# The gate's normalising rounds inside VectorE's first expert, shorter mask building, and two VectorE jobs moved to other steps

**Trace summary.** The page is one execution under the profiler, slowest core; times in us unless marked ns, Lnnn a source line. Parts: engine busy times, 40 slices in busy tenths (PEclk is TensorE's granted clock), DMA queues, the critical chain, the costliest instruction groups (busy, mean ns, idle before and its releaser), DMA issues.

```text
span 2381.2 us, 49884 instructions
## 1 busy us (share of the span) xinstructions
PE 2230.3 (94%) x21222; PEld 1395.2 (59%) x21222; DVE 974.5 (41%) x1619; ACT 716.4 (30%) x1388; POOL 470.3 (20%) x550
## 2 busy tenths in 40 slices
PE   3589999999999979996999999999999999999999
PEld 2477777777777845553555555555555555555555
DVE  6766666666665322321232222222223322222222
ACT  3555555555555411110111111111111111111111
POOL 6334444433443325443000000000000000000000
PEclk9699999999999989998999999999999999999999
DMA  2211111101100210010000001001001000000000
GB/s 85 75 22 22 22 22 22 22 16 22 22 15 6 108 54 0 0 53 0 0 27 26 0 0 53 0 0 53 0 0 53 0 0 0 0 0 0 27 26 26
DMA packets 92632, 52.46 MB, mean 22 GB/s; under 512 B 75696, under 2 KB 89008, under 8 KB 92112
## 3 DMA queue, kind: packets, MB, share of 16 engines
q1 hardware_dynamic: 89632, 44.14, 6.5%
q10 hardware_dynamic: 2864, 6.30, 0.7%
HBM read 45.72 MB, written 4.72 MB: 21 GB/s over the span
## 4 chain that ended last, share of the span: by engine, by line
PE 79%; issue 8%; POOL 6%; DVE 5%; ACT 2%; POOLq 0%; DMA 0%; DVEq 0%; SPq 0%
PE pC L685 13%; PE pP L672 13%; PE pZ L672 13%; PE pM L588 7%; PE pM L602 7%; PE pA L685 7%; PE pB L685 7%; PE pP L449 2%; POOL sums L835 2%; PE pP L434 2%; PE pC L418 1%; DVE ad L1117 1%; PE pZ L453 1%; DVE IP L1130 1%; POOL psum L826 1%
## 5 line engine op out<-in xcount | busy, mean ns | idle before, releaser
L672 PE MATMUL pP<-x,wf 128*128 x1728 | 408.1, 382 | 31.8 <-DVE h L1274 31.6
L1033 ACT ACTIVATE h<-pP 128x512 f16<-128x512 f32 x192 | 114.7, 597 | 973.4 <-PE pP L672 973.4
L672 PE MATMUL pZ<-x,wf 128*128 x1728 | 405.2, 380 | 0.0
L685 PE MATMUL pC<-wf,h 128*128 128x384 f16 x2304 | 382.2, 326 | 0.0
L685 PEld LDWEIGHTS pC<-wf,h 128*128 128x128 f16 x2304 | 225.4, 98 | 149.0
L672 PEld LDWEIGHTS pP<-x,wf 128*128 128x128 f16 x1728 | 169.7, 98 | 233.2 <-DVE h L1274 32.5
L672 PEld LDWEIGHTS pZ<-x,wf 128*128 128x128 f16 x1728 | 169.4, 98 | 205.2 <-issue 2.2
L1274 DVE SCALAR_TENSOR_TENSOR h<-pP,h 128x512 f16<-128x512 f32 x192 | 132.8, 691 | 280.4 <-ACT h L1033 280.4
L1274 DVE SCALAR_TENSOR_TENSOR h<-pZ,h 128x512 f16<-128x512 f32 x192 | 132.8, 691 | 238.4 <-ACT h L1033 238.4
L588 PE MATMUL pM<-x,wf 128*128 128x256 f16 x1728 | 223.9, 277 | 5.8 <-DVE g L1191 5.5
L602 PE MATMUL pM<-h,wf 128*128 128x256 f16 x1728 | 215.4, 274 | 0.6 <-DVE g L1191 0.6
(11 more groups left out here) (179 smaller groups left out, 2404.5 us busy)
## 6 DMA issues: line engine op xcount, KB each, us to landing
stage<-in_moe_w SPq DMA_DIRECT2D x16, 1536.0 KB, 10.0
k_in<-in_k SPq DMA_DIRECT2D x24, 192.0 KB, 3.7
x<-in_q SPq DMA_DIRECT2D x24, 192.0 KB, 3.5
v_in<-in_v SPq DMA_DIRECT2D x24, 192.0 KB, 2.8
out<-out_sb SPq DMA_DIRECT2D x5, 768.0 KB, 3.5
x<-in_moe_w_in ACTq DMA_DIRECT2D x1, 3072.0 KB, 12.2
x<-in_moe_w_out ACTq DMA_DIRECT2D x1, 3072.0 KB, 13.0
out<-out_sb SPq DMA_DIRECT2D x1, 576.0 KB, 3.0
```

The source lines that it names most:

```text
L672: ins = pe.matmul(pH[f % 2][:, :], a, m, start=kd == 0 and i == 0, stop=kd == KD - 1 and i == 2)
L685: ins = pe.matmul(dst[:, 0:DM], a, m, start=f == 0 and i == 0, stop=f == FT2 - 1 and i == 2)
L1033: nc.scalar.activation(hbuf[:, 0, f, :], pH[f % 2][:, :], ACT.Relu).then_inc(s_hh_ready, 1)
```

**Timings so far.**

| | before |
|---|---|
| median of 3 runs | 2384.86 us (2382.82 to 2385.31) |
| the profiled execution | 2382.92 us |
| its span | 2381.2 us |
| mean granted clock of TensorE | 0.981 |
| TensorE (PE) busy | 2230.3 us, 94% |
| VectorE (DVE) busy | 974.5 us, 41% |
| ScalarE (ACT) busy | 716.4 us, 30% |
| GpSimd (POOL) busy | 470.3 us, 20% |
| instruction loads (queue q8) | 110 packets, 1.80 MB |

**Computes.**

```python
for t in range(S):                       # attention: B=4, H=8, S=768, D=48
    y[:, :, t] = q_t @ state
    state += beta_t * outer(k_t, v_t - k_t @ state)
h = x @ w_in                             # MLP: 384 -> 2048 -> 384
x = (h * sigmoid(h)) @ w_out
logits = x @ w_gate                      # mixture: 8 experts, 384 -> 1024 -> 384
P = np.exp(logits - logits.max())        # 3072 x 8
for _ in range(8):
    P /= P.sum(1, keepdims=True) + 1e-09
    P /= P.sum(0, keepdims=True) + 1e-09
    P *= N / E
for e in range(E):
    out += P[:, e:e+1] * (np.maximum(x @ w1[e], 0) @ w2[e])
```

**Patch.** Four things change. GpSimd builds the masks from `ident16` and five pairs of selections in place of seven, does what needs no data before it waits for the first norms, and makes `zmask` before `lmask`. VectorE makes the low weight halves of periods 0 and 2 at the end of the even steps 2 to 12 in place of the odd steps 1 to 11. The next unit's diagonal blocks move from step 11 of VectorE to step 10, ahead of `bottom_z`. And the gate: VectorE copies the logits out of PSUM, ScalarE takes the exponential after the first block of the first expert, the rounds run in VectorE after output tiles 0 and 2 of blocks 0 to 3 (the reciprocal is an operation of VectorE's, not a power with a correction), GpSimd does only the sums over partitions; the output of blocks 0 to 3 is scaled by GpSimd, that of blocks 4 and 5 by VectorE as it is stored.

```diff
+    ITERS = 8
+    LATE = ITERS // 2
...
-            def masks():
-
-                const(nc.gpsimd.memset(blocks, 1.0))
-                for lev in range(LEV + 1):
+            def block_masks(levels):
+
+                for lev in levels:
                     w = 1 << lev
                     v_ = blocks[:, lev, :].rearrange("p (n w) -> p n w", w=w)
                     const(nc.gpsimd.affine_select(out=v_, in_=v_, compare_op=ALU.is_ge, fill=0.0, base=0,
                                                   pattern=[[-w, C // w], [0, w]], channel_multiplier=1))
                     const(nc.gpsimd.affine_select(out=v_, in_=v_, compare_op=ALU.is_ge, fill=0.0, base=w - 1,
                                                   pattern=[[w, C // w], [0, w]], channel_multiplier=-1))
-                const(nc.gpsimd.memset(lower, 1.0))
-                const(nc.gpsimd.affine_select(out=lower, in_=lower, compare_op=ALU.is_gt, fill=0.0,
-                                              base=0, pattern=[[-1, C]], channel_multiplier=1))
+
+            def level_masks():
+
                 for r in HALVES:
                     const(nc.gpsimd.tensor_copy(ident_h[r, :], ident16[r, r]))
 
-                    for dst, lev, half_ in ((lmask[r], slice(0, LEV), lower), (zmask[r].unsqueeze(1), slice(0, 1), upper)):
+                for r in HALVES:
+                    for dst, lev, half_ in ((zmask[r].unsqueeze(1), slice(0, 1), upper), (lmask[r], slice(0, LEV), lower)):
                         n_ = lev.stop
                         const(nc.gpsimd.tensor_tensor(dst, blocks[r, lev, r], blocks[r, 1:n_ + 1, r], ALU.subtract))
...
             pool.sem_inc(s_glo_ready, GR)
+
+            const(nc.gpsimd.memset(blocks[:, 1:LEV + 1, :], 1.0))
+            const(nc.gpsimd.memset(lower, 1.0))
+            const(nc.gpsimd.affine_select(out=lower, in_=lower, compare_op=ALU.is_gt, fill=0.0,
+                                          base=0, pattern=[[-1, C]], channel_multiplier=1))
+            const(nc.gpsimd.tensor_copy(blocks[:, 0, :], ident16[:, :]))
             root(0)
-            masks()
+            block_masks(range(1, LEV))
+            level_masks()
             first = unit(0)
             beta_k(first)
...
             pool.wait_ge(s_lmax_part, 1)
-            step(nc.gpsimd.memset(minus_one[:, :], -1.0))
-            step(nc.gpsimd.partition_all_reduce(lmax[:, 1:2], lmax[:, 0:1], 128, RMAX))
+            nc.gpsimd.partition_all_reduce(lmax[:, 1:2], lmax[:, 0:1], 128, RMAX).then_inc(s_lmax_step, 1)
+            pool.wait_ge(s_lmax_step, 1)
             nc.gpsimd.tensor_scalar(lmax[:, 2:3], lmax[:, 1:2], -1.0 / (SX * SWG), None, ALU.mult).then_inc(s_lmax_all, 1)
-            pool.wait_ge(s_exp_done, 1)
-            for it in range(8):
-
-                half_sums(NE, probs[:, :, :], psum[:, :, :], lambda x, lo, hi: x[:, :, lo:hi])
-                step(nc.gpsimd.tensor_scalar(sums[:, 0, :], psum[:, :, 0], EPS, None, ALU.add))
-                reciprocals(NT)
-                step(nc.gpsimd.tensor_tensor(probs[:, :, :], probs[:, :, :],
-                                             sums[:, 1, :].unsqueeze(2).to_broadcast([128, NT, NE]), ALU.mult))
-
-                half_sums(NT, probs[:, :, :], psum[:, :, :], lambda x, lo, hi: x[:, lo:hi, :])
-                step(nc.gpsimd.partition_all_reduce(sums[:, 1, 0:NE], psum[:, 0, :], 128, RADD))
-                step(nc.gpsimd.tensor_scalar(sums[:, 0, 0:NE], sums[:, 1, 0:NE], EPS, None, ALU.add))
-                reciprocals(NE)
-                step(nc.gpsimd.tensor_tensor(probs[:, :, :], probs[:, :, :],
-                                             sums[:, 1, 0:NE].unsqueeze(1).to_broadcast([128, NT, NE]), ALU.mult))
-                step(nc.gpsimd.tensor_scalar(probs[:, :, :], probs[:, :, :], float(T) / NE, None, ALU.mult))
-            step(nc.gpsimd.tensor_scalar(pscl[:, :, :], probs[:, :, :], 1.0 / (SX * SE1 * SE2), None, ALU.mult))
-
-            for n in range(NBLK):
-                pool.wait_ge(s_ye_added, SUB * (n + 2))
+            for it in range(ITERS):
+                pool.wait_ge(s_col_part, it + 1)
+                nc.gpsimd.partition_all_reduce(col_sums[:, :], col_part[:, :], 128, RADD).then_inc(s_col_sums, 1)
+
+            pool.wait_ge(s_pscl, 1)
+            for n in range(LATE):
                 rows = slice(SUB * n, SUB * n + SUB)
                 nc.gpsimd.tensor_tensor(out_sb[:, rows, :], out_sb[:, rows, :],
                                         pscl[:, rows, 0:1].to_broadcast([128, SUB, DM]), ALU.mult).then_inc(s_scaled, 1)
...
-            act.wait_ge(s_lmax_all, 1)
-            nc.scalar.activation(probs[:].rearrange("p t e -> p (t e)"), pL[:, 0:NT * NE], ACT.Exp,
-                                 bias=lmax[:, 2:3], scale=1.0 / (SX * SWG)).then_inc(s_exp_done, 1)
+            def weights():
+                act.wait_ge(s_lmax_all, 1)
+                nc.scalar.activation(probs[:].rearrange("p t e -> p (t e)"), probs[:].rearrange("p t e -> p (t e)"),
+                                     ACT.Exp, bias=lmax[:, 2:3], scale=1.0 / (SX * SWG)).then_inc(s_exp_done, 1)
+
+            def expert_block(e, p, convert, n):
+                blk = e * NBLK + n
+                for f in range(FT2):
+                    act.wait_ge(s_h_done, blk * FT2 + f + 1)
+                    nc.scalar.activation(hbuf[:, 0, f, :], pH[f % 2][:, :], ACT.Relu).then_inc(s_hh_ready, 1)
+                    if f == FT2 - 1 and convert:
+                        act.wait_ge(*staged(e, p))
+                        part = ds(n * WC, WC)
+                        nc.scalar.activation(wf[1 - p][:, 0, part], stage[1 - p][:, part], ACT.Copy,
+                                             scale=SE1).then_inc(s_wconv_hi, 1)
 
             def expert(e, p, convert):
                 with act.Fori(0, NBLK) as n:
-                    blk = e * NBLK + n
-                    for f in range(FT2):
-                        act.wait_ge(s_h_done, blk * FT2 + f + 1)
-                        nc.scalar.activation(hbuf[:, 0, f, :], pH[f % 2][:, :], ACT.Relu).then_inc(s_hh_ready, 1)
-                        if f == FT2 - 1 and convert:
-                            act.wait_ge(*staged(e, p))
-                            part = ds(n * WC, WC)
-                            nc.scalar.activation(wf[1 - p][:, 0, part], stage[1 - p][:, part], ACT.Copy,
-                                                 scale=SE1).then_inc(s_wconv_hi, 1)
-
-            expert(0, 0, True)
+                    expert_block(e, p, convert, n)
+
+            for n in range(NBLK):
+                expert_block(0, 0, True, n)
+                if n == 0:
+                    weights()
...
                     if d and s == 10:
                         low_x(d)
+                    if x and s == 10:
+                        diagonal_blocks(x)
                     if u and s == 11:
                         bottom_z(u)
-                    if x and s == 11:
-                        diagonal_blocks(x)
                     if u and s == 12:
                         right_side(u)
                     if x and s == 13:
                         start_z(x)
-                    if n in (0, 2) and s % 2 and s < 2 * LEV:
-                        low_weights(n // 2, s // 2)
+                    if n in (0, 2) and s % 2 == 0 and 2 <= s <= 2 * LEV:
+                        low_weights(n // 2, s // 2 - 1)
...
             dve.wait_ge(s_logits_done, NT)
-            nc.vector.tensor_reduce(lmax[:, 0:1], pL[:, 0:NT * NE], AX.X, ALU.max).then_inc(s_lmax_part, 1)
+            nc.vector.tensor_copy(probs[:].rearrange("p t e -> p (t e)"), pL[:, 0:NT * NE]).then_inc(s_logits_out, 1)
+            dve.wait_ge(s_logits_out, 1)
+            nc.vector.tensor_reduce(lmax[:, 0:1], probs[:].rearrange("p t e -> p (t e)"), AX.X,
+                                    ALU.max).then_inc(s_lmax_part, 1)
 
 
             dve.sem_inc(s_hl_ready, 2)
             dve.sem_inc(s_ye_added, SUB)
 
-            def expert(e, p, convert, first):
+            linked = [0]
+
+            def link(ins):
+
+                linked[0] += 1
+                ins.then_inc(s_sk_step, 1)
+                dve.wait_ge(s_sk_step, linked[0])
+
+            def scale_columns(it):
+                dve.wait_ge(s_col_sums, it + 1)
+                link(nc.vector.tensor_scalar(sums[:, 0, 0:NE], col_sums[:, :], EPS, None, ALU.add))
+                link(nc.vector.reciprocal(sums[:, 1, 0:NE], sums[:, 0, 0:NE]))
+                link(nc.vector.tensor_scalar(sums[:, 2, 0:NE], sums[:, 1, 0:NE], float(T) / NE, None, ALU.mult))
+                link(nc.vector.tensor_tensor(probs[:, :, :], probs[:, :, :],
+                                             sums[:, 2, 0:NE].unsqueeze(1).to_broadcast([128, NT, NE]), ALU.mult))
+
+            def scale_rows(it):
+                if it == 0:
+                    dve.wait_ge(s_exp_done, 1)
+                link(nc.vector.tensor_reduce(sums[:, 0, :], probs[:, :, :], AX.X, ALU.add))
```

(72 more changed lines are left out.)

**After the run.** New time over old: 0.982, so faster.

The kernel after takes 2341.32 us (median of 4 runs, 2340.19 to 2343.55) against 2385.02 us before (median of 4 runs): 43.7 us less, a ratio of 0.982 with a 95% interval of 0.9803 to 0.9837.

The account below looks back on a forecast made before the run. The prediction took TensorE to bound the expert stage, apart from two waits for the gate, and the opening to be a chain without slack. Gains of 36 + 4 + 11 + 0 = 51 us gave 2334 us, with 2320 to 2350 for 8 in 10.

Parts of the forecast that it names:

- The two stops: TensorE's waits for the gate, 13.69 us in the first expert and 17.87 in the second; with slow matmuls about 36 us gained.
- The gaps beside the reductions: GpSimd's stops around each cross-partition reduction, 6.95 us behind one; with only reductions in the rounds, most should go.
- Shorter mask building: Opening: VectorE idles 5.32 us for the masks; fewer and earlier selections give back about 4 us.
- Low weight halves one step later: Periods 0 and 2: weight parts no longer delay the masked step; 1 us per level, 11 us in all.
- The diagonal blocks in step 10: About nothing: TensorE's 1.52 us wait grows by 0.7 us in even periods and odd ones end sooner by as much.
- The other side: Slower, about 2395 us: VectorE's queue blocked, late reductions stop TensorE, opening gains nothing; chance of over 0.2% slower 0.02.

**Why the prediction was right, and where a term was off.**

**The main cause.** The gain is the gate's: from the first expert's first matmul to the end the kernel after takes 36.6 us less (1498.04 us against 1534.62), of 41.6 in the two profiled executions. Before, GpSimd's chain (the maximum at 847 us, eight rounds of 27.4 us on average, the scaling until 1099 us) set when the second expert could go on; TensorE stood 13.69 us at the start of the first expert and 17.87 us in the second, and behind each stop its granted clock was 0.50 for 4 to 5 us. After, VectorE does the row work between its copies, the scaling is done at 996.9 us, 51 us ahead of the first addition that needs it, and TensorE has no stop of over 0.7 us from there to the end. The stretch took 1498.04 us again when GpSimd's subtraction was held back in the attention, so it does not hang on that part of the kernel, and 1534.87 us when the exponential alone was moved in the kernel before.

**The two stops, summed to 36 us.** The size was right, 36.6 us, since both went together. But the two do not add up one by one: with the exponential's new place alone in the kernel before, the time was 2386.1 us against 2384.49, and the second wait grew from 17.87 to 33.03 us. Only with the rounds shortened does the place of the exponential count, and then for 10.7 us in one run (2352.02 us with it back in front). The stop there was 7.20 us and not 13.69, which goes with a `memset` that no longer stands ahead of the first reduction; before, 8.2 us lay between them. The rest of the 36.6 us is the shorter rounds' and the split scaling's, and no run separates these two. An estimate from the rows: GpSimd scaled six blocks in 16.32 us and now scales four in 10.90, so the split saves it some 5 us, a tenth of the 51 us of slack.

**The gaps beside the reductions, read as a change of GpSimd's code that would mostly go.** They do belong to the change between the two kinds of operation: with a small operation put ahead of each reduction they came back (5.8 to 6.2 us in, 7.0 to 7.6 us out). But the time with them back was 2341.23 us against 2341.32, so nothing of the gain rests on their going. That code is loaded in them is not shown. The Trainium skill, page "GPSIMD Engine Reference", section "2.1 Instruction dispatch", gives about 6 us for the first call of freshly loaded code, which no instruction of the profile shows. The gap of some 5.9 us ahead of the rounds' reductions is of that size; the 8.2 us ahead of the maximum's and the 6.8 to 9.9 us on the way back are longer.

**Shorter mask building, forecast at 4 us.** The first masked step came at 28.68 us instead of 32.69, 4.0 us sooner, and VectorE's wait ahead of it fell by 3.6 us. No run put the mask building back alone.

**Low weight halves one step later, forecast at 1 us a level and 11 us in all.** The mechanism was right, the size too large. Periods 0 and 2 became 4.25 and 4.28 us shorter, and with the halves put back into the odd steps they took 30.87 and 34.24 us again and the kernel 7.5 us more. The forecast gave every level the full delay. In period 0 the first four steps from one mask to the next gained 0.6 to 1.4 us each, and the last two nothing (6.74 us against 6.72, 7.58 against 7.46): there the next unit's norms and a low half that took 3.15 us beside GpSimd stood ahead of the mask. In period 2 the last step lost 1.7 us, with a wait before the merge of 4.43 us instead of 3.54.

**The diagonal blocks in step 10, forecast at about nothing.** The diagonal blocks now stand ahead of the copy that TensorE waits for before the merge (the matmuls that join the two halves of a unit's inverse). The forecast was 0.7 us more of wait in even periods and as much less in odd ones. This term was off, by 6.1 us over the periods with MLP tiles. The waits came out as forecast: the even periods' wait rose from 1.52 to 2.25 us and the odd periods' 0.89 us went, about nothing in total. What the sum left out is the clock: behind the wait of 2.25 us the granted clock was 0.50 for some 3 us, so that 12 matmuls took 2.74 us instead of 1.48. In undisturbed stretches an odd and an even period together grew from 63.6 to 64.8 us, of which those 1.26 us less 0.16 us of shorter waits explain 1.1; the split between the two (odd 32.67 to 32.46, even 30.94 to 32.38) is blurred by matmuls that moved from one to the other. Some periods gained: before, the clock also fell behind the 0.89 us wait in periods 17 and 19 (33.70 us), and after it did not. With the diagonal blocks back in step 11 the kernel took 2337.3 us, 4.0 us less; it was not the whole 6.1, since the clock then fell behind the 0.9 us waits of more odd periods than in the kernel before. The Trainium skill, page "TensorE: Matmul & The Clock Gate", section "Part 1: The HAM clock gate (the "warmup" mystery)", tells of a half and a full rate of the clock, set by how busy TensorE has been. The windows of this trace agree (0.50 and 1.00).

**The other side, slower by blocked queues.** It asked for diagonal blocks that hold VectorE's queue for over 2 us in all 24 units, and for sums so late that TensorE stops 5 us in each of four blocks. The second never came: the sums stopped TensorE nowhere. The first came by half: in the even periods the two operations took 4.34 us, in the odd ones 0.84, and what TensorE paid for the former was 0.7 us more of wait and the slower clock behind it. Its time of 2395 us does not follow from its terms: 24 times 2 us and four times 5 us against the 36 us of gain give 2417.

In all 51 us were forecast and 43.7 measured (41.6 in the profiled pair). Against the profiled pair 2.3 us too much were put down for the weight halves, 6.1 too much for the periods with MLP tiles, 0.6 too little for the gate, and 1.5 us is what the last unit's stretch up to the first expert grew by. Of that 1.5 us the logits' copy explains 0.4 (84.22 us with only that and the exponential's place in the kernel before, against 83.81). The other 1.1 us goes for the most part with the clock once more: the granted clock was 0.58 in the first 2 us of the stretch, behind the last even period's wait, and 18 matmuls took 3.08 us there, against 2.14 us with the diagonal blocks back in step 11, where the stretch took 84.20 us.

**What to carry to other kernels.**

Two stops of the same engine are not two costs until one has asked what chain runs beside them: where a helper engine's chain spans both, removing the first only lengthens the second. A wait can cost more than its length, since the clock may fall behind it: here waits of 2.25 us cost 3.7 us each. Read the durations of the matmuls behind a wait, not the wait alone. And where two engines' operations end within a few tenths of a microsecond of each other, time after time, try holding the less urgent one back: one such wait on GpSimd brought 38.1 us here, nearly as much as the whole change (2303.2 us against 2341.32).

**What the runs showed of the hardware.**

- VectorE's fp16 addition from and to SBUF stood still while a subtraction of GpSimd's that had started first ran: two operations took 4.34 us beside it and 0.84 us with GpSimd held back, and each ended about 0.3 us behind one of GpSimd's. VectorE's copy and negation out of PSUM took 0.69 us either way. The Trainium skill, page "SBUF — State Buffer", section "Who interferes with whom", says that a VectorE instruction with two SBUF inputs contends with a GpSimd instruction that reads SBUF, that the port pair they share is an exclusive lock, and that the order of issue decides who blocks. This trace agrees. What had not been expected is the price in a tuned pipeline, 38.1 us from one wait.
- GpSimd needed 5.8 to 6.2 us before a sum over partitions that followed an ordinary operation (8.2 us before the maximum's reduction), and 6.8 to 8.6 us, once 9.9, before an ordinary operation that followed a reduction. When the reduction stood behind a wait of 12.6 or 15.9 us, or the ordinary operation behind one of 10.9 to 11.5 us, the gap did not show: it seems to pass during the wait.
- The clock did not follow the length of the wait alone. In even periods it fell behind each wait of 2.25 us and directly behind none of 1.52. In odd periods, where another wait of 0.92 us stands 2.4 us ahead, it fell behind some waits of 0.89 us and not behind others.
- The queue of instruction loads moved 110 packets and 1.80 MB in every one of these kernels, with two such changes in a round of the gate or none, so the gaps leave no mark in it.
